# Attention and two MLPs on one core: keys, values and sink values of the first head pairs in another order

**Profile.** The page is one execution under the profiler, slowest core; times in us unless marked ns, Lnnn a source line. Parts: engine busy times, 40 slices in busy tenths (PEclk is TensorE's granted clock), DMA queues, the critical chain, the costliest instruction groups (busy, mean ns, idle before and its releaser), DMA issues.

```text
span 633.6 us, 10744 instructions
## 1 busy us (share of the span) xinstructions
PE 626.4 (99%) x3677; PEld 541.6 (85%) x3677; DVE 478.4 (76%) x976; ACT 424.6 (67%) x822; POOL 366.0 (58%) x409
## 2 busy tenths in 40 slices
PE   8999999999999999999999999999999999999998
PEld 6788888888888888888888889999999999989896
DVE  6889999798888888888888875486854676744443
ACT  5999999898876866667789876445453545443431
POOL 6667767454440000000247869998988899988840
PEclk9999999999999999999999999999999999999999
DMA  6635443233330000010111122121214121232101
GB/s 155 175 81 117 89 97 93 67 100 100 100 101 0 1 1 1 1 28 6 36 50 50 51 67 84 34 68 34 66 35 133 38 63 39 63 105 63 34 2 67
DMA packets 81575, 39.51 MB, mean 62 GB/s; under 512 B 42864, under 2 KB 75888, under 8 KB 81520
## 3 DMA queue, kind: packets, MB, share of 16 engines
q1 hardware_dynamic: 79744, 38.29, 21.6%
q10 hardware_dynamic: 1776, 0.52, 0.3%
HBM read 35.13 MB, written 3.15 MB: 60 GB/s over the span
## 4 chain that ended last, share of the span: by engine, by line
PE 95%; DVE 2%; ACT 1%; POOL 1%; DMA 0%; issue 0%; ACTq 0%; DVEq 0%
PE bank L648 31%; PE bank L649 29%; PE bank L650 29%; PE bank L699 2%; PE bank L661 2%; PE bank L700 1%; PE bank L707 1%; DMA k_nat<-in_k_dram 0%; DVE probs L1285 0%; ACT probs L1014 0%; DVE qk_t L1251 0%; DVE PT L1270 0%; POOL v_pad L598 0%; POOL probs L583 0%; PE bank L684 0%; ACT qk_t L981 0%
## 5 line engine op out<-in xcount | busy, mean ns | idle before, releaser
L523 POOL TENSOR_TENSOR W<-wo_st,W 128x512 fp32r<-128x512 f32 x16 | 20.8, 1299 | 143.8 <-ACT W L1126 143.8
L648 PE MATMUL bank<-XS,WR 128*128 128x256 f32 x336 | 95.1, 283 | 0.0
L650 PE MATMUL bank<-XS,WR 128*128 128x256 f32 x336 | 95.1, 283 | 0.0
L649 PE MATMUL bank<-XS,WR 128*128 128x256 f32 x336 | 95.0, 283 | 0.0
L648 PE MATMUL bank<-W,G 128*128 128x512 f32 (+1 forms) x193 | 75.4, 391 | 0.0
L649 PE MATMUL bank<-W,G 128*128 128x512 f32 (+1 forms) x193 | 75.4, 391 | 0.0
L648 PE MATMUL bank<-X,W 128*128 128x512 f32 x192 | 75.0, 391 | 0.0
L650 PE MATMUL bank<-W,G 128*128 128x512 f32 (+1 forms) x193 | 74.9, 388 | 0.0
L648 PE MATMUL bank<-G,W 128*128 128x512 f32 x192 | 74.9, 390 | 0.0
L650 PE MATMUL bank<-X,W 128*128 128x512 f32 x192 | 74.8, 389 | 0.0
L649 PE MATMUL bank<-G,W 128*128 128x512 f32 x192 | 74.8, 389 | 0.0
(11 more groups left out here) (153 smaller groups left out, 1806.7 us busy)
## 6 DMA issues: line engine op xcount, KB each, us to landing
stage<-in_moe_w_in_dram SPq DMA_DIRECT2D x64, 256.0 KB, 2.8
stage<-in_moe_w_out_dram SPq DMA_DIRECT2D x16, 256.0 KB, 3.0
wo_st<-in_moe_w_out_dram SPq DMA_DIRECT2D x16, 256.0 KB, 2.6
q_nat<-in_q_dram SPq DMA_DIRECT2D x48, 64.0 KB, 2.2
v_nat<-in_v_dram SPq DMA_DIRECT2D x16, 192.0 KB, 3.1
k_nat<-in_k_dram SPq DMA_DIRECT2D x42, 64.0 KB, 2.2
out_dram<-out SPq DMA_DIRECT2D x5, 256.0 KB, 3.7
out_dram<-h SPq DMA_DIRECT2D x3, 256.0 KB, 3.2
```

Source lines behind the costliest of these rows:

```text
L523: g.tensor_tensor(W[:, 1, f, LO, :], wo_st[:, f % 2, :], W[:, 1, f, HI, :].bitcast(F32), ALU.subtract).then_inc(wo_lo, 1)
L648: pe.matmul(o, wh, mh, start=start, stop=False, skip_group_check=skip)
L649: pe.matmul(o, wh, ml, start=False, stop=False, skip_group_check=skip)
L650: return pe.matmul(o, wl, mh, start=False, stop=stop, skip_group_check=skip)
```

**Timings so far.**

| what | value |
|---|---|
| time, median of 3 runs | 634.67 us (634.42 to 635.25) |
| profiled execution, own time | 635.32 us |
| its span in the trace | 633.6 us |
| TensorE matmul busy | 626.4 us, 99% |
| VectorE busy | 478.4 us, 76% |
| ScalarE busy | 424.6 us, 67% |
| GpSimd busy | 366.0 us, 58% |
| TensorE's share of the chain that ended last | 95% |

**Task.**

```python
scores = q @ k.T / sqrt(64)                  # 2 batches x 8 heads, 768 tokens
keep = (pos_k < 4) | (0 <= pos_q - pos_k < 128)   # 4 sinks, window 128
x = softmax(where(keep, scores, -1e9)) @ v   # then heads are joined: 1536 x 512
h = x @ w_in                                 # 512 x 2048
g = (a0 + a1*h + a2*h**2 + a3*h**3) / (1 + |b0|*|h| + |b1|*h**2 + 1e-6)
y = g @ w_out                                # 2048 x 512
h = y @ w_in2; out = (h * sigmoid(1.702*h)) @ w_out2
```

**Patch.** On the sync engine the four broadcast loads of the sink values go from before the requests of the second pair's queries and keys to behind them. ScalarE requests the second third of the first keys ahead of the load of its function table. In the first pair alone, the high part of the values is made after step 0 and not after step 3, and the two halves of its low part in steps 1 and 4 and not 4 and 5. The high parts of the sink values are made in step 4 and not 2, the low parts in steps 5 and 6, one each, and not both in step 3.

```diff
+    V_LOW_AT = ((1, 4), (V_AT + 1, V_AT + 2))
@@ sync
             load_v(0)
-            for i in range(SINK):
-                sp.dma_start(v_snk[i:P:SINK, :, :, :].rearrange("p u h d -> p (u h) d"),
-                             v_sinks[i].to_broadcast([P // SINK, 2 * UNITS, D])).then_inc(v_snk_loaded, 16)
...
             reload_qk(1, 0)
             reload_qk(1, 1)
             reload_qk(1, 2)
+            for i in range(SINK):
+                sp.dma_start(v_snk[i:P:SINK, :, :, :].rearrange("p u h d -> p (u h) d"),
+                             v_sinks[i].to_broadcast([P // SINK, 2 * UNITS, D])).then_inc(v_snk_loaded, 16)
             load_w(0)
@@ gpsimd
-                    if n in (V_AT + 1, V_AT + 2):
-                        v_low(u, n - V_AT - 1)
+                    if n in V_LOW_AT[min(u, 1)]:
+                        v_low(u, V_LOW_AT[min(u, 1)].index(n))
@@ scalar
             load_first_k(0)
+            load_first_k(1)
             sc.preload_act_table_set("natural_log_exp_and_others")
-            load_first_k(1)
             load_first_k(2)
...
-                    if u == 0 and n == 2:
+                    if gs == 4:
                         v_sinks_high()
-                    if n == V_AT:
+                    if n == (V_AT if u else 0):
                         v_high(u)
@@ vector
-                    if gs == 3:
-                        v_sinks_low(0)
-                        v_sinks_low(1)
+                    if gs in (5, 6):
+                        v_sinks_low(gs - 5)
```

**After the run.** Run time stayed within half a per cent, up by 0.24%.

The changed kernel took 636.58 us (median of 22 runs, 634.58 to 639.61) against 634.78 us for the kernel before (22 runs beside them, 634.37 to 637.34). The medians differ by 1.8 us. The ratio on record is 1.0024, 95% interval 1.0014 to 1.0033 (the two medians alone give 1.0028), so the kernel is slower, clear of the noise. The runs list the mean granted clock of TensorE too, and it splits them: in 9 of the 22 it is 1.000, and their median is 635.08 us; in 13 it is 0.997 or 0.994, and their median is 637.25 us. The kernel before never fell under 0.999 in the 35 runs that stand beside the experiments. The profiled execution took 636.52 us, its span is 634.7 us.

The account below looks back on a forecast made before the run. The prediction took ScalarE to pace the middle of the first 25 us, with TensorE saturated afterwards. It summed -0.7 us from values and GpSimd and +0.5 us from late broadcasts and VectorE to -0.2 us: 634.5 us, range 633.6 to 635.5.

Parts of the forecast that it names:

- ScalarE paced the stretch from 15 to 20 us: Middle of the first 25 us: ScalarE sets the pace, busy for all 5.00 us from 15 to 20 us.
- making the first pair's values ahead of it frees ScalarE and GpSimd: The 0.84 us copy at 16.64 moves into a 0.71 us ScalarE wait; GpSimd's chain, costing TensorE 0.67 us at 21.69, goes.
- the 0.7 us that the sum gave: Expected gain on ScalarE from early values, 0.84 less about 0.15 us overlap; TensorE can take back about 0.67 us.
- the broadcasts, requested behind the second pair's queries and keys, land at about 18 us: Four requests take until 13.0 us, the broadcasts 2.76 us more, each landing 3.0 us after its request.
- let ScalarE wait for about 1 us: ScalarE reaches the sink products at about 17 us; an estimated 1 us wait in its order eats the gain there.
- the late broadcasts and VectorE together cost +0.5 us: Loss from late broadcasts plus VectorE's 1.6 us of sink work where the second pair's first scores come in: +0.5 us.
- TensorE fills its waits with transposes without use until it is saturated: First 25 us: idle transposes fill TensorE's waits, so the end moves only by how much sooner its steady work starts.
- the outcome to the other side, 636.2 us: Strongest slower way: broadcasts land at 19 us or later and ScalarE's delay goes through to TensorE in full: 636.2 us.
- the second pair's sooner queries and keys bring nothing by themselves: Second pair's loads: no gain from requesting them sooner, since no transpose of that pair waited for a load.
- VectorE's sink work behind the first pair costs something: VectorE has 1.6 us of sink work where the second pair's first scores come in; counted within the +0.5 us.

Follow-up runs that it names:

- the values late: The changed kernel with the values back in their old steps (high part after step 3, low halves in steps 4 and 5): 636.09 us, ratio 1.0019.

**Why the prediction was wrong.**

The prediction was 634.5 us, in a range of 633.6 to 635.5; the measured 636.58 us is above it.

- That ScalarE paced the stretch from 15 to 20 us, and that making the first pair's values ahead of it frees ScalarE and GpSimd: right by the traces. GpSimd's subtraction moved from 17.57 to 10.13 us, and TensorE no longer waits for GpSimd there; before the wait shows on it, it is ahead of the kernel before by 1.69 us in the traces, more than the 0.7 us that the sum gave, though 0.46 us of that lead comes from the transposes of the second third of the queries and keys, which ran slower in the trace of the kernel before. But at the end little of it is seen: with the four broadcast loads put back and all else as changed the kernel took 634.24 us against 634.55 us, and the ratio, 0.9999, has 1 in its interval. How much of the lead is due to the values, and how much to the earlier request for the second third of the first keys, which the prediction left out, was not tried apart.
- That the broadcasts, requested behind the second pair's queries and keys, land at about 18 us and let ScalarE wait for about 1 us: right. They landed at 17.66 us, and it waited 1.23 us. The transfers were as quick as before, 3.0 us from request to landing by the median; only the requests were late.
- That the late broadcasts and VectorE together cost +0.5 us, against -0.7: this is the step that failed. The prediction had put the wait itself at 1 us and counted it as half of that, without a reason, on the premise that TensorE fills its waits with transposes without use until it is saturated. Those stand only in the first six steps; the wait came out in the eighth, as one gap of 1.24 us. And after that gap the granted clock fell from 1.00 to 0.50, from about 22.2 to 25.7 us. The price of the clock stood nowhere in the sum, and by the kernel's own runs it is the term that carried the time out of the range: the 9 runs of the changed kernel with a mean clock of 1.000 have a median of 635.08 us, inside it, and the 13 with a lower one have 637.25 us.
- What the two parts came to in the traces: with the loads put back, the transposes behind the gap come at 20.33 us, in the changed kernel at 21.35, 1.02 us later (1.33 us if its lead of 0.31 us ahead of the gap is counted); that is the wait. From those transposes to the first products with the extra sink values the changed kernel took 31.66 - 21.35 = 10.31 us, the one with the loads put back 29.54 - 20.33 = 9.21 us: 1.10 us for the clock. Together 2.1 us, and the spans differ by 2.2 us.
- That the outcome to the other side, 636.2 us, a figure given without its working, needs the broadcasts to land at 19 us or later: wrong. They landed on time, and the time was still 636.58 us.
- That the second pair's sooner queries and keys bring nothing by themselves: not tried alone. That VectorE's sink work behind the first pair costs something: not seen. With it one step later still, and ScalarE's products with it, the kernel took 633.95 us.

The main cause, outright: the four broadcast loads of the sink values were put behind the twelve requests of the second pair, which follow TensorE's transposes, while ScalarE's use of them moved only two steps, and ScalarE stopped for 1.23 us in front of them, which left TensorE idle for 1.24 us and was followed in 13 of 22 runs by a lower clock. With the loads put back alone the kernel took 634.24 us; with the loads left late and their use one step later it took 633.95 us; as changed it took 636.58 us. The 2.3 us that the place of the loads costs are the wait itself and TensorE's clock. With the gap filled by twelve useless transposes the wait stayed, the clock held, and the kernel took 635.64 us. The wait is 0.8 us by the runs with the clock held, and at most 1.4 us by the filled gap; the clock is 1.1 us in the traces, and 2.2 us between the two kinds of runs.

What stays open: in 2 of 11 runs each with the loads put back (636.3 us) and with the gap filled (637.7 us), and in 2 of 35 of the kernel before (636.8 and 636.9 us), the time is some 2 us longer at a mean clock of 0.999 or more. No trace shows one of them, so a part of the longest runs of the changed kernel (up to 639.61 us) may be due to this and not to the gap.

**What to carry to other kernels.**

When a load is moved behind others, work out when it lands by its new place in the issuing order, and move every use of it, on each in-order engine, past that time; here one step, some 2 us, decided between 636.58 and 633.95 us. A wait far from TensorE is not priced by its length alone: look whether it comes out as one unbroken gap there, and whether anything fills that gap, since a gap of 1.24 us was followed by a lower clock in 13 of 22 runs, at 2.2 us between the medians. Where a cost comes and goes from run to run like this, the range has to cover both kinds of runs. Transposes without use held the clock but did not give back the wait, so they are the second choice behind taking the wait away.

**What the runs showed of the hardware.**

- Gaps of 0.34, 0.54 and 0.67 us in front of the same transposes left the clock at 1.00; with gaps of 1.24 and 1.03 us there it fell to 0.50 in the profiled executions, once some 0.9 us after the gap (at about 22.2 us), once inside it (at about 21.0 us, with the transposes at 21.55). It was not so in every run: 9 of 22 runs of the changed kernel and 5 of 12 with the values late kept a mean clock of 1.000.
- The length of the gap does not decide alone. With the sinks a step later TensorE had stood for 1.03 us early on, and the clock of the rows is 1.00 there and behind it; the transposes behind that gap took 0.30 us, and 0.27 us from the next on. In the changed kernel the same gap was 0.94 us.

```profile
6.83 0.30 PE L662 MATMUL bank<-ident,q_nat 128*128 128x128 f32 x1 [1.03 <-DVE qk_t L1259]
```

- In the first microseconds the clock of the rows and the pace of the transposes differ: the rows say 1.00 from 0 to 10 us, yet a transpose takes 0.42 us up to about 5 us in the changed kernel and up to about 8 us in the kernel before, and 0.27 us later.
- The lower clock lasted some 3.4 us in the changed kernel (22.2 to 25.7 us) although TensorE was busy all the while. Up to the products with the extra sink values it cost 1.1 us of it against the kernel with the loads early (10.31 against 9.21 us).
